# Finer passes for low parts, and three steps of VectorE one tile sooner, in a three-block transformer kernel

### What is the reference?

```python
x = attention(q, k, v)                  # 4 x 12 heads, 448 tokens, 64 wide, capped by tanh -> x: 4 x 448 x 768
theta = x @ w_theta                     # first mixer
y = w_tok_r @ (x * cos(theta)) + w_tok_i @ (x * sin(theta))
u = x + y
x = u + max(u @ w_ch, 0)
h = max(x^T @ w_tok1, 0) @ w_tok2       # second mixer
u = x + h^T
out = u + max(u @ w_ch1, 0) @ w_ch2
```

### What does the change do?

The low parts of an odd batch are made in three passes of 128 tokens, each of which is signalled by itself, instead of one pass of all 448; the last 64 tokens, which its tiles don't read, are left out, in the high part too. TensorE waits at each tile of the first half for the pass that it reads, instead of at the phase for the whole batch. VectorE makes the low part of z of tile 7 (the last of the second phase) at the end of iteration 8 instead of in iteration 9, and the first two additions of the first mixing in iteration 8 instead of 9.

```diff
@@ ScalarE, make_x_hi(b)
-                act.activation(x_hi[:, :, 0:SEQ], x_of(b), ACT.Copy).then_inc(x_hi_made, 1)
+                width = SEQ if b % 2 == 0 else 3 * P
+                act.activation(x_hi[:, :, 0:width], x_of(b)[:, :, 0:width], ACT.Copy).then_inc(x_hi_made, 1)
@@ VectorE, make_x_lo(b)
-                lo = dve.tensor_tensor(x_lo[:, :, 0:SEQ], x_b, x_hi[:, :, 0:SEQ].bitcast(F32),
-                                       ALU.subtract)
                 if b % 2 == 0:
+                    dve.tensor_tensor(x_lo[:, :, 0:SEQ], x_b, x_hi[:, :, 0:SEQ].bitcast(F32), ALU.subtract)
                     next_b = x_of(b + 1)
-                    lo = dve.tensor_tensor(x_lo[:, :, SEQ:XW], next_b[:, :, SEQ - TAIL:SEQ],
-                                           x_hi[:, :, SEQ:XW].bitcast(F32), ALU.subtract)
-                lo.then_inc(x_lo_made, 1)
+                    dve.tensor_tensor(x_lo[:, :, SEQ:XW], next_b[:, :, SEQ - TAIL:SEQ],
+                                      x_hi[:, :, SEQ:XW].bitcast(F32), ALU.subtract).then_inc(x_lo_made, 1)
+                else:
+                    for tokens in range(3):
+                        part = slice(tokens * P, (tokens + 1) * P)
+                        dve.tensor_tensor(x_lo[:, :, part], x_b[:, :, part], x_hi[:, :, part].bitcast(F32),
+                                          ALU.subtract).then_inc(x_lo_made, 1)
@@ VectorE, the loop over tiles
-                if n >= 2 and n != STARTS[1] + 1:
+                if n >= 2 and n not in (STARTS[1] + 1, STARTS[2] + 1):
                     make_z_lo(n - 2)
                 if n + AHEAD < N_ANGLES:
                     turn_rows(n + AHEAD)
-                if n == STARTS[1]:
+                if n in (STARTS[1], STARTS[2]):
                     make_z_lo(n - 1)
                 for j in range(2, len(PHASE_TILES)):
-                    for m, d in ((1, 0), (1, 1), (2, 2)):
+                    for m, d in (((0, 0), (0, 1)) if j == 2 else ((1, 0), (1, 1))) + ((2, 2),):
                         if n == STARTS[j] + m:
                             add_mixed(j - 2, d)
@@ TensorE, angle(n)
                 after(pe, angles_ready, n - 3)
+                if half == 0:
+                    pe.wait_ge(x_lo_made, 4 * (b // 2) + 1 + (t + 1 if b % 2 else 0))
@@ TensorE, behind the last pair of heads, and at each phase
-                    pe.wait_ge(x_lo_made, 1)
@@
-                if j % 2 == 0:
-                    pe.wait_ge(x_lo_made, j // 2 + 1)
```

### Where does the old version spend its time?

How to read it: one execution, slowest core, us unless ns; L and a number is a source line. 1 busy time by engine, 2 the same in 40 slices (tenths; PEclk the granted TensorE clock), 3 DMA queues, 4 the chain that set the end, 5 groups by cost and what they waited for, 6 DMA issues and landing times.

```text
span 838.5 us, 12740 instructions
## 1 busy us (share of the span) xinstructions
PE 827.6 (99%) x4976; PEld 716.5 (85%) x4976; DVE 570.2 (68%) x878; ACT 398.1 (47%) x559; POOL 115.1 (14%) x79
## 2 busy tenths in 40 slices
PE   9999999998999999999999999999999999999997
PEld 6555555588999999999999999999999999999997
DVE  5898999989867685863647589778535177771311
ACT  6999999857556554713122234444242134441110
POOL 0354546322000000043332000000000000000000
PEclk9999999999999999999999999999999999999999
DMA  6547665244312221336664552543523265532221
GB/s 178 164 125 193 166 185 143 59 122 119 95 48 55 59 62 34 113 113 214 195 173 127 147 165 80 179 112 107 188 57 122 57 201 149 169 95 57 60 101 66
DMA packets 90380, 101.71 MB, mean 121 GB/s; under 512 B 37680, under 2 KB 88016, under 8 KB 90320
## 3 DMA queue, kind: packets, MB, share of 16 engines
q1 hardware_dynamic: 90096, 100.67, 41.9%
q10 hardware_dynamic: 224, 0.23, 0.1%
HBM read 76.62 MB, written 24.24 MB: 120 GB/s over the span
## 4 chain that ended last, share of the span: by engine, by line
PE 80%; DVE 12%; issue 4%; ACT 2%; DMA 1%; SPq 1%; POOL 0%; DVEq 0%; POOLq 0%; ACTq 0%
PE psum L1442 24%; PE psum L1444 24%; PE psum L1443 24%; PE psum L1498 3%; DVE tile_sums L1006 2%; PE psum L1454 2%; DVE tile_sums L1013 1%; DVE kq_hi L991 1%; ACT ring L784 1%; PE psum L1456 1%; DVE x_t L1019 1%; PE psum L1525 1%; DVE cos_z L1109 1%; DVE sum_rows L1028 1%; DVE kq_lo L993 1%
## 5 line engine op out<-in xcount | busy, mean ns | idle before, releaser
L1198 DVE TENSOR_TENSOR part_lo<-part_raw,part_hi 128x384 fp32r<-128x384 f32 x132 | 72.5, 553 | 81.5 <-ACT part_hi L878 81.5
L878 ACT ACTIVATE part_hi<-part_raw 128x384 fp32r<-128x384 f32 x132 | 64.5, 516 | 124.1 <-DMA part_raw<-moe_w_ch 113.8
L1442 PE MATMUL psum<-h_hi,part_hi 128*128 128x448 f32 x288 | 104.5, 363 | 0.0
L1444 PE MATMUL psum<-h_hi,part_lo 128*128 128x448 f32 x288 | 104.4, 362 | 0.0
L1443 PE MATMUL psum<-h_lo,part_hi 128*128 128x448 f32 x288 | 103.7, 360 | 0.0
L1442 PE MATMUL psum<-block_hi,part_hi 128*128 128x448 f32 x252 | 91.5, 363 | 0.0
L1444 PE MATMUL psum<-block_hi,part_lo 128*128 128x448 f32 x252 | 91.3, 362 | 0.0
L1443 PE MATMUL psum<-block_lo,part_hi 128*128 128x448 f32 x252 | 90.8, 360 | 0.0
L1498 PE MATMUL psum<-ring,values 128*32 128x448 f32 x768 | 81.4, 542 | 0.8 <-issue 0.8
L784 ACT ACTIVATE ring<-psum,score_scale 128x1344 f32<-128x1344 f32 (+1 forms) x48 | 75.3, 1568 | 9.2 <-PE psum L1456 6.0
L787 ACT ACTIVATE ring<-ring,cap_col 128x1344 f32<-128x1344 f32 (+1 forms) x48 | 77.2, 1607 | 1.6
(11 more groups left out here) (153 smaller groups left out, 2018.6 us busy)
## 6 DMA issues: line engine op xcount, KB each, us to landing
part_raw<-moe_w_ch SPq DMA_DIRECT2D x84, 192.0 KB, 2.3
kq_raw<-kq_t SPq DMA_DIRECT2D x47, 224.0 KB, 3.9
part_raw<-quad_scratch SPq DMA_DIRECT2D x48, 192.0 KB, 2.4
values<-v SPq DMA_DIRECT2D x48, 112.0 KB, 3.4
inverse_rows<-inverse_scratch SPq DMA_DIRECT2D x12, 448.0 KB, 6.3
rows_scratch<-turned SPq DMA_DIRECT2D x112, 48.0 KB, 1.7
x_rows<-rows_scratch SPq DMA_DIRECT2D x28, 192.0 KB, 2.4
block_scratch<-block_turned SPq DMA_DIRECT2D x32, 168.0 KB, 3.6
```

The costliest lines, as they stand in the source:

```text
L878: act.activation(part_hi[SLOTS[q]][:, :], part_raw[SLOTS[q]][:, :], ACT.Copy).then_inc(part_hi_made, 1)
L1198: dve.tensor_tensor(part_lo[slot][:, :], part_raw[slot][:, :], part_hi[slot][:, :].bitcast(F32), ALU.subtract).then_inc(part_lo_made, 1)
L1442: pe.matmul(out, left[0], right[0], start=start, stop=False)
L1444: return pe.matmul(out, left[1], right[0], start=False, stop=stop)
```

### What were the times without the change?

| | |
|---|---|
| median of 3 runs | 839.73 us (839.29 to 840.95) |
| the profiled execution | 840.34 us, span 838.5 us |
| TensorE busy | 827.6 us, 99% |
| VectorE busy | 570.2 us, 68% |
| ScalarE busy | 398.1 us, 47% |
| GpSimd busy | 115.1 us, 14% |
| granted TensorE clock | 1.0 |

### Faster or slower?

About level: a run takes 0.34% less time than it did.

| | before | after |
|---|---|---|
| median of 8 runs each | 840.93 us (839.29 to 842.91) | 838.02 us (836.46 to 839.38) |
| ratio, 95% interval | | 0.9966 [0.9953, 0.9979] |
| span of the profiled execution | 838.5 us | 835.9 us |
| TensorE busy | 827.6 us | 827.9 us |
| VectorE busy | 570.2 us | 569.8 us |

What follows compares the result with a forecast made beforehand. TensorE was taken to bound the kernel; with both waits gone it starts 2.6 us sooner, 839.7 - 2.6 = 837.1, plus 0.2 us for ScalarE's chain: 837.3 us. Range 836.3 to 838.5.

Steps and rivals of the forecast that it cites:

- The first term: TensorE's wait for the low part of x: the first 768-column pass lands at 207.4, so 2.0 us won.
- The second term: TensorE's wait for the low part of z: subtraction moved one tile sooner, TensorE starts near 220.05, 2.6 us sooner.
- the first gain: 2.0 us won at the wait for the low part of x, mostly lost without moving the low part of z.
- an allowance of 0.2 for ScalarE: 0.2 us allowed for the chain on ScalarE, raising the forecast from 837.1 to 837.3 us.
- The way to slower: VectorE waits for ScalarE's high part, then 2 us of moved work delays range reduction; TensorE waits for angles: 841.5 us.

### Why was the prediction right?

**What bounds the stretch.** The prediction said that TensorE bounds the kernel, and that two pauses in the first mixer, 2.1 us for the low part of x and 0.6 us for the low part of z, were what the change could give back. That held, and it is the main cause of the outcome. TensorE's busy time stayed (827.6 and 827.9 us) and both pauses vanished. From matmul start to matmul start they were worth 2.28 and 0.77 us, 3.05 us together; the time fell from 840.93 to 838.02 us, by 2.9 us, ratio 0.9966 [0.9953, 0.9979].

**The first term, 2.0 us.** The prediction priced a pass of 128 tokens (768 columns) at 0.95 us, and a pass took 0.95 us. The page VectorE: DVE Perf Modes of the Trainium skill gives (N + 151) / 0.96 ns for a float32 addition of two tensors in its section on the errata; by it a pass of 768 would be 957 ns, an estimate, and the median of six was 952 ns, so the trace agrees. The prediction had this pass end just behind TensorE's arrival; it ended at 207.10, ahead of it (207.70), and the term came out at 2.28 us. That surplus is luck of this execution: VectorE began the low part of x 1.35 us ahead of the last matmul of the mixing, against 0.53 us in the kernel before, although both do the same work up to there, because GpSimd had stretched three of its instructions and not four. With the old lead the pass would have ended 0.42 us behind that matmul's start and about 2.0 us would have been won (an estimate from the two traces). That the passes must be three is shown by a kernel with one pass of 2,304 columns in their place: TensorE waited 1.9 us again, and it took 838.54 us against 840.64, ratio 0.9980 [0.9970, 0.9991].

**The second term, and that both are needed.** The prediction had the low part of z end at 220.0 and TensorE start again at 220.05; it ended at 219.92 and TensorE started at 220.07. The agreement to 0.02 us is in part luck, since in this execution the mixing ahead ended 0.55 us later. Counted from its last matmul, TensorE was predicted to start again after 13.10 us and did so after 12.57 us, against 15.71 us in the kernel before. The prediction also said that without moving the low part of z the first gain would mostly be lost. With the passes alone the kernel took 840.52 us against 839.93, ratio 1.0004 [0.9994, 1.0014]: the wait for x was gone and the wait for z had grown from 0.6 to 1.5 us. With the low part of z and the additions moved but the single pass kept, it took 839.23 against 839.93, ratio 0.9995 [0.9986, 1.0004]. Neither half gives a gain that these intervals show; together they give 2.9 us.

**The size.** The gain forecast was 2.4 us, 2.6 less an allowance of 0.2 for ScalarE; it lies below the 2.9 us measured but inside its interval of 1.8 to 4.0 us. The time forecast, 837.3 us, is nevertheless below the 838.02 us measured, because it was counted from 839.73 us, the median of three runs of the kernel before, and that of all eight was 840.93.

**The two additions.** The prediction only said that they would come in time for the second feature block, and they did (ended at 220.99; the block began at 221.31). They are as necessary as the rest: with the passes and the moved low part of z but the additions left where they were, TensorE waited 1.8 us for the first of them and the kernel took 840.13 us against 839.93, ratio 1.0004 [0.9995, 1.0013]. And their place matters: moved while the low part of z was not, they made the kernel slower, 842.19 us against 839.93, ratio 1.0023 [1.0011, 1.0035], with a wait of 2.9 us for the low part that now stood behind them.

**The way to slower.** The prediction feared that the moved work would make VectorE's next range reduction late, and that TensorE would then wait for angles. The slip did come, by 1.7 us (from 219.23 to 220.91), but no wait followed on TensorE: the angle that needs the bank which this reduction reads comes only behind the mixing.

**What the prediction did not see.** It took VectorE's late start on the low part of x, 206.42, as given. In the kernel before with GpSimd's last four head scalings cut to 32 of 448 columns, the rest left unscaled, four VectorE instructions fell from 5.65 to 2.14 us, both pauses vanished without any of the change, and the time was 837.32 against 840.64 us, ratio 0.9962 [0.9950, 0.9975]. So the pauses that the change removes were made by GpSimd slowing VectorE; the change hides that loss and does not remove it.

**What stays open.** With the additions left behind, the median lies above what the wait in the trace would give; with the additions but not the low part of z moved, the kernel is slower by over a microsecond than its wait gives, at the middle of the interval. Part of this goes with the granted clock. In the kernel before, 29 executions with a mean granted clock of 0.999 or 1.0 had a median of 839.81 us and five with a lower one 841.20 us. Of the kernel with the additions left behind 6 of 11 executions were at the lower clock, of the one with the additions alone moved 5 of 11. By their other executions (five and six) the medians are 839.36 and 840.60 us, a gain of about 0.5 and a loss of about 0.8 us against 839.81, near the 1.0 and 0.6 us expected. Why the clock was lower in some executions is not shown, nor whether the order of the work has a part in it. All eight executions of the whole change were at 0.999 or 1.0. The 840.93 us of the kernel before that they are compared with is the highest of its three medians (839.93 over 34 and 840.64 over 15 executions on other occasions), and the clocks of those eight are not on record, so the 2.9 us may hold some of this as well. How often three and how often four instructions are stretched, which moves the waits by 0.9 us, was not counted, and ScalarE's shorter copy of the high part was not tried by itself.

### What carries over to other kernels?

Where an engine that is filled without idle time feeds the bounding one at several points, as VectorE does here, a wait shortened at one point can be paid back at the next: list the arrival times of all following hand-overs and move every one that comes late, in the order in which they are wanted (here two halves gave nothing measurable each and 2.9 us together). Before reordering, look at whether the feeder's instructions have their usual length in that stretch; the same instruction at 0.55 and at 1.42 us pointed here to a neighbour that is in its way, GpSimd, and taking that away was worth as much as the whole reordering.

### What did the runs show of the hardware?

- While GpSimd multiplied two tensors in SBUF (its last four scalings), VectorE's instructions with both inputs in SBUF took 1.41 to 1.54 us instead of about 0.55. Of those with a single input the clamp (TENSOR_SCALAR) took 1.20 us instead of 0.36, while the transposition was not slowed (0.58 us). Nor was the one that reads PSUM beside SBUF (0.52 us). The kernel after shows slowed and unslowed ones inside GpSimd's 5.36 us from 200.06:

```profile
200.43 1.42 DVE L1135 TENSOR_TENSOR tail_z<-cos_z,x_rows 64x384 f32<-64x384 f32 x1
...
203.31 0.58 DVE L1086 STREAM_TRANSPOSE turned<-x_t 128x384 f32<-128x384 f32 x1
203.81 0.52 DVE L1109 SCALAR_TENSOR_TENSOR reduced<-turns,psum 128x384 f32<-128x384 f32 x1
204.36 1.48 DVE L1113 SCALAR_TENSOR_TENSOR cos_z<-turns,reduced 128x384 f32<-128x384 f32 x1
```

  The Trainium skill, page SBUF — State Buffer, section Who interferes with whom, says that a VectorE instruction with two SBUF inputs contends with a GpSimd instruction that reads SBUF, and its section Summary: rules for kernel authors that the second of the two to issue is blocked until the first finishes. The trace agrees that they contend, and its sizes fit the blocking: the additional time, about 0.9 us, is less than one GpSimd instruction (5.36 / 4 = 1.34 us), as for an instruction that waits for the rest of one and then runs. Which of the two issued first at each is not shown.
- Cutting a VectorE pass into three cost 0.14 us: three passes of 768 columns took 2.69 us from first start to last end, one of 2,304 columns 2.55 us.
